# Low parts of the probabilities on VectorE alone, value halves over two steps, and token tiles of 512

### Which function is being tuned?

```python
q_pool = q.reshape(B, H, S // 2, 2, D).mean(axis=3)         # B=4, H=8, S=1152, D=64
scores = scale * q_pool @ k.T;  scores -= max(scores)
attn = exp(scores) / (sum(exp(scores)) + 1e-9)
x = (attn @ v)                                              # laid out as 2304 tokens x 512
x = silu(x @ w_in) @ w_out                                  # 512 -> 2048 -> 512
a, b = x @ w1, x @ w2                                       # 512 -> 1024, twice
out = ((a * b) @ w3) @ w_out2                               # 1024 -> 1024 -> 512
```

### Which lines change?

- VectorE subtracts the low part of every unit from PSUM, and GpSimd none. `pF` is gone, and the rings of `pH` and `pL` have four buffers where they had three.
- The second half of a unit's `values` is held back by one step of the unit loop, but for the end of each output half (the steps where the unit's number in its half is 1 and 2).
- The 15 blocks of the maximum stand at steps 17, 0 and 2 to 14, where they stood at 17 and 0 to 13. VectorE reduces a block ahead of the unit's subtraction, where it did so behind it.
- The dense blocks take tiles of 512 tokens, four and a last one of 256, where they had six of 384. Their loops are unrolled, and the output of the gate has one full-precision buffer for two.
- Other work of VectorE and GpSimd (`v_hi`, `w_hi`, `w_lo`, `sum_q`) moves by a step, and the scratch space for dynamic DMA is set to 4096 bytes.

```diff
-    RING = 3
+    ITEM_STEP = {17: 0, 0: 1, **{s: s for s in range(2, ITEMS)}}
+    RING = 4
     assert NC == 9 and Q <= 1024 and KW <= 512 and ITEMS == QT * KB == 15
 
-    TILE = 384
-    TILES = TOK // TILE
+    TILE = 512
+    TILES = -(-TOK // TILE)
+    assert TILES % 2 == 1 and 3 <= TILES and TILE <= 512
...
-            pF = [sb(f"pF{r}", [2, HALF], F32, st) for r in range(2)]
             pH = [sb(f"pH{r}", [2, HALF], F32R, st) for r in range(RING)]
             pL = [sb(f"pL{r}", [2, HALF], F32R, st) for r in range(RING)]
...
+        for j in (1, 0):
             xH[j] = sb(f"xH{j}", [KC, TILE], F32R, ffn)
             xL[j] = sb(f"xL{j}", [KC, TILE], F32R, ffn)
+            if j == 1:
+                with ExitStack() as st:
+                    fstage = [sb(f"fstage{r}", [FOLDW], F32, st) for r in range(2)]
...
-            gF = [sb(f"gF{r}", [TILE], F32, st) for r in range(2)]
+            gF = sb("gF", [TILE], F32, st)
...
-        LO_POOL = (ALL - 1) // RING
-        LO_DVE = ALL - LO_POOL
-
-        def by_pool(n):
-
-            return n % RING == RING - 1 and n != ALL - 1
-
-        def lo_done(n):
-
-            pools = min((n + 1) // RING, LO_POOL)
-            return (pL_pool, pools) if by_pool(n) else (pL_dve, n + 1 - pools)
+        def span(t):
+
+            return slice(t * TILE, min(TOK, (t + 1) * TILE))
+
+        def width(t):
+
+            return slice(0, min(TILE, TOK - t * TILE))
+
+        def item_at(p, s):
+
+            if s < 0:
+                return item_at(p - 1, s + UNITS) if p > 0 else None
+            if p == 0 and s < 2:
+                return 1, s
+            if s not in ITEM_STEP:
+                return None
+            into = p + (2 if s == UNITS - 1 else 1)
+            return (into, ITEM_STEP[s]) if into < PAIRS else None
...
-            def p_lo(n):
-                pool.wait_ge(pF_ready, n + 1)
-                pool.wait_ge(pH_ready, n + 1)
-                need(pool, pv_done, 2 * (n - RING + 1))
-                r = n % RING
-                pool.tensor_tensor(pL[r][:], pF[n // RING % 2][:], pH[r][:].bitcast(F32), ALU.subtract
-                                   ).then_inc(pL_pool, 1)
 
             def w_lo(i):
...
-                p_lo(n + 2)
                 v_lo(p, 2)
-                w_lo(p)
-                p_lo(n + 5)
                 if more2:
                     sum_q(p + 2)
-                p_lo(n + 8)
+                w_lo(p)
                 if more2:
                     q_lo(p + 2, 0)
-                p_lo(n + 11)
                 if not first:
-                    normalize(p - 1, 1, lo_done(n + 11))
+                    normalize(p - 1, 1, (qL_ready, 2 * (p + 2) + 1) if more2 else (winL_ready, p + 1))
                 if more2:
                     k_lo(p + 2, 0)
                 if not first:
                     normalize(p - 1, 0, (normalized, 2 * p - 1))
-                p_lo(n + 14)
                 if more2:
                     k_lo(p + 2, 1)
                 if more:
                     v_lo(p + 1, 0)
-                if by_pool(n + 17):
-                    p_lo(n + 17)
-            normalize(PAIRS - 1, 1, lo_done(ALL - 4))
+            normalize(PAIRS - 1, 1, (normalized, 2 * (PAIRS - 1)))
...
-                if by_pool(n):
-                    need(act, pL_pool, n // RING - 1)
-                    act.activation(pF[n // RING % 2][:], scores, ACT.Exp, scale=SCALE).then_inc(pF_ready, 1)
-                else:
-                    act.activation(scores, scores, ACT.Exp, scale=SCALE).then_inc(pF_ready, 1)
+                act.activation(scores, scores, ACT.Exp, scale=SCALE).then_inc(pF_ready, 1)
...
-            x_hi(0, 0, xH_ready, (h_ready, 0))
+            x_hi(0, 1, xH_ready, (h_ready, 0))
...
-            def silu(n, r):
+            def silu(n, r, w):
                 act.wait_ge(h_ready, n + 1)
-                need(act, gL_ready, n - 1)
-                act.activation(gF[r][:], hbank[r], ACT.Silu).then_inc(silu_done, 1)
+                need(act, gL_ready, n)
+                act.activation(gF[:, w], hbank[r][:, w], ACT.Silu).then_inc(silu_done, 1)
                 act.wait_ge(silu_done, n + 1)
                 need(act, g_used, n - 1)
-                act.copy(gH[r][:], gF[r][:]).then_inc(gH_ready, 1)
+                act.copy(gH[r][:, w], gF[:, w]).then_inc(gH_ready, 1)
...
-                    if n > 0 and not by_pool(n - 1):
+                    item = item_at(p, u - 1)
+                    if u == 17 and more:
+                        place_odd(p + 1)
+                    if item is not None:
+                        take_max(*item)
+                    if u == 15 and more:
+                        reduce_max(p + 1)
+                    if n > 0:
                         p_lo(n - 1)
-                    if u == 0 and more:
-                        take_max(p + 1, 0)
-                    if u == 0 and not first:
-                        v_hi(p, 1)
-                    if u == 3:
-                        v_hi(p, 2)
-                    if u == 5 and not first:
-                        guard_sums(p - 1)
-                    if u == 6 and not first:
-                        recip(p - 1)
-                    if u == 6:
-                        w_hi(p)
                     if u == 15 and more:
-                        v_hi(p + 1, 0)
-                    if u < ITEMS - 1 and more:
-                        take_max(p + 1, u + 1)
-                    if u == ITEMS - 1 and more:
-                        reduce_max(p + 1)
-                    if u == ITEMS and more:
                         negate_hi(p + 1)
                         negate_lo(p + 1)
-                    if u == ITEMS + 1 and more:
-                        place_odd(p + 1)
+                    if u == 1 and not first:
+                        v_hi(p, 1)
+                    if u == 4:
+                        v_hi(p, 2)
+                    if u == 6 and not first:
+                        guard_sums(p - 1)
+                    if u == 7 and not first:
+                        recip(p - 1)
+                    if u == 7:
+                        w_hi(p)
+                    if u == 16 and more:
+                        v_hi(p + 1, 0)
...
-                if n >= 2:
-                    pe.wait_ge(*((pF_ready, n - 1) if by_pool(n - 2) else lo_done(n - 2)))
+                need(pe, pL_dve, n - 1)
...
-                    pe.wait_ge(*lo_done(n))
+                    pe.wait_ge(pL_dve, n + 1)
...
-            pe.wait_ge(m_placed_even, 2)
-            pe.wait_ge(m_placed_odd, 1)
-            score_max(1, 0)
 
             for p in range(PAIRS):
                 for u in range(UNITS):
                     n = UNITS * p + u
-                    item = (p + 1, u + 1) if u < ITEMS - 1 else (p + 2, 0) if u == UNITS - 1 else None
-                    if item is not None and item[0] >= PAIRS:
-                        item = None
-                    evacuated = u in (LAG, NC + LAG)
-                    early = item is None and n >= LAG and not evacuated
-                    if early:
+                    item = item_at(p, u)
+                    if u % NC == 1 and n > LAG:
+                        values(n - LAG - 1, 1)
                         values(n - LAG, 0)
+                        if item is not None:
+                            score_max(*item)
+                        score_t(p, u)
+                        values(n - LAG, 1)
+                        continue
+                    if u == LAG and item is not None:
+                        score_max(*item)
                     score_t(p, u)
-                    if u == ITEMS + 1 and p + 1 < PAIRS:
+                    if u == NC + LAG and item is not None:
+                        score_max(*item)
+                    if u == 16 and p + 1 < PAIRS:
                         turn_max(p + 1)
-                    if u == UNITS - 1 and item is not None:
-                        pe.wait_ge(m_placed_even, 2 * (p + 2))
-                        pe.wait_ge(m_placed_odd, p + 2)
-                    if n >= LAG and not early and not (evacuated and item is not None):
+                    if u % NC != LAG:
+                        if n > LAG:
+                            values(n - LAG - 1, 1)
+                        if u == UNITS - 1 and item is not None:
+                            pe.wait_ge(m_placed_even, 2 * (p + 2))
+                            pe.wait_ge(m_placed_odd, p + 2)
+                        if item is not None:
+                            score_max(*item)
+                    if n >= LAG:
                         values(n - LAG, 0)
-                    if item is not None:
-                        score_max(*item)
-                    if n >= LAG and evacuated and item is not None:
-                        values(n - LAG, 0)
-                    if n >= LAG:
-                        values(n - LAG, 1)
-            for n in range(ALL - LAG, ALL):
-                values(n, 0)
-                values(n, 1)
```

(98 more changed lines are left out.)

### What did one profiled run look like?

The page is one execution under the profiler, slowest core; times in us unless marked ns, Lnnn a source line. Parts: engine busy times, 40 slices in busy tenths (PEclk is TensorE's granted clock), DMA queues, the critical chain, the costliest instruction groups (busy, mean ns, idle before and its releaser), DMA issues.

```text
span 1392.1 us, 27745 instructions
## 1 busy us (share of the span) xinstructions
PE 1319.0 (95%) x11568; PEld 1270.8 (91%) x11568; DVE 589.2 (42%) x931; ACT 610.7 (44%) x1174; POOL 341.0 (24%) x294
## 2 busy tenths in 40 slices
PE   6999999999999999988999999999999999999998
PEld 5888888888888888878999999999998999999998
DVE  6666666666666666633311111111126322222211
ACT  3666666666666666665423222222225322211211
POOL 4455555555565555441000000000000000000000
PEclk9999999999999999999999999999999999999999
DMA  3122222212211221102200000000107000000000
GB/s 130 43 69 69 69 69 69 69 38 67 68 53 53 67 69 52 35 18 62 61 1 1 1 1 0 1 2 7 39 1 257 1 23 1 23 24 0 23 23 23
DMA packets 25834, 58.65 MB, mean 42 GB/s; under 512 B 7152, under 2 KB 10352, under 8 KB 25712
## 3 DMA queue, kind: packets, MB, share of 16 engines
q1 hardware_dynamic: 25712, 56.91, 12.7%
HBM read 52.04 MB, written 4.79 MB: 41 GB/s over the span
## 4 chain that ended last, share of the span: by engine, by line
PE 75%; issue 9%; POOL 7%; ACT 5%; DVE 3%; DMA 1%; POOLq 0%; DVEq 0%; SPq 0%; ACTq 0%
PE psum L873 18%; PE psum L874 18%; PE psum L875 18%; PE psum L940 10%; PE psum L890 6%; POOL pL L401 5%; PE psum L919 4%; DVE mx L672 2%; ACT pH L477 2%; POOL vL L393 2%; PE psum L921 1%; ACT psum L482 1%; ACT tmpA L497 0%; ACT mrow L489 0%; ACT tmpB L498 0%
## 5 line engine op out<-in xcount | busy, mean ns | idle before, releaser
L672 DVE TENSOR_REDUCE mx<-psum 128x2 f32<-128x768 f32 x240 | 229.1, 958 | 155.7 <-PE psum L890 155.6
L477 ACT ACTIVATE pH<-psum 128x576 fp32r<-128x576 f32 x288 | 188.7, 655 | 212.9 <-PE psum L921 212.6
L940 PE MATMUL psum<-pH,vH 64*128 64x288 f32 x1152 | 192.8, 313 | 44.8 <-POOL pL L401 35.7
L802 DVE TENSOR_TENSOR gL<-gF,gH 128x384 fp32r<-128x384 f32 x96 | 53.6, 558 | 309.4 <-ACT gH L568 309.4
L940 PEld LDWEIGHTS psum<-pH,vH 64*128 64x128 f32 x1152 | 118.5, 184 | 69.0 <-POOL pL L401 43.7
L940 PE MATMUL psum<-pH,vL 64*128 64x288 f32 x1152 | 180.4, 291 | 0.0
L940 PE MATMUL psum<-pL,vH 64*128 64x288 f32 x1152 | 180.1, 291 | 0.0
L401 POOL TENSOR_TENSOR pL<-pF,pH 128x576 fp32r<-128x576 f32 x95 | 134.9, 1420 | 136.5 <-ACT pF L480 136.5
L706 DVE TENSOR_TENSOR pL<-psum,pH 128x576 fp32r<-128x576 f32 x193 | 144.8, 750 | 54.9 <-ACT psum L482 54.9
L565 ACT ACTIVATE gF<-psum 128x384 f32<-128x384 f32 x96 | 47.2, 492 | 267.1 <-PE psum L875 267.0
L874 PE MATMUL psum<-xL,winH 128*128 128x384 f32 x384 | 128.8, 335 | 1.6 <-issue 1.6
(11 more groups left out here) (96 smaller groups left out, 2819.1 us busy)
## 6 DMA issues: line engine op xcount, KB each, us to landing
qraw<-in_qT SPq DMA_DIRECT2D x16, 576.0 KB, 4.0
kraw<-in_kT SPq DMA_DIRECT2D x16, 576.0 KB, 3.8
vraw<-in_v SPq DMA_DIRECT2D x16, 576.0 KB, 3.7
rsums<-recips SPq DMA_DIRECT2D x32, 144.0 KB, 3.0
outT<-oS SPq DMA_DIRECT2D x6, 768.0 KB, 3.5
wstage<-in_w_in SPq DMA_DIRECT2D x16, 256.0 KB, 4.2
fstage<-in_w3T SPq DMA_DIRECT2D x8, 512.0 KB, 4.6
w12stage<-in_w SPq DMA_DIRECT2D x8, 512.0 KB, 4.6
```

Of the source, the lines that this page charges most:

```text
L477: act.activation(pH[r][:], scores, ACT.Exp, scale=SCALE).then_inc(pH_ready, 1)
L672: dve.tensor_reduce(mx[:, qt, :, kb], bank[:, :, 0:KW], AX.X, ALU.max).then_inc(max_taken, 1)
L802: dve.tensor_tensor(gL[r][:], gF[r][:], gH[r][:].bitcast(F32), ALU.subtract).then_inc(gL_ready, 1)
L940: last = pe.matmul(obank[hd], vals[own(rows_of), c, hd:hd + 2, :].rearrange("p e d -> p (e d)"), probs[own(rows_of), hd, :], start=(c == 0 ...
```

### What were the times without the change?

| | |
|---|---|
| time, median of 3 runs | 1394.36 us (1393.01 to 1394.84) |
| the profiled execution: time, span | 1393.86 us, 1392.1 us |
| granted TensorE clock, mean | 0.996 |
| PE busy | 1319.0 us (95%) |
| DVE busy | 589.2 us (42%) |
| ACT busy | 610.7 us (44%) |
| POOL busy | 341.0 us (24%) |
| largest wait of PE: L940 for POOL's `pL` (L401) | 35.7 us, 34 times |
| attention, first dense block, fold, second dense block | about 0 to 643, 643 to 1040, 1040 to 1090, 1090 to 1392 us |

### What did the forecast say?

TensorE was taken to set the attention's pace, though not at its own rate, losing some 5.6 us per pair. Saving 56 us over 15.5 pairs and 2 in the dense stages gave 1394 - 56 - 2 = 1336 us, range 1316 to 1368.

### Faster or slower?

Faster: a run takes 3.6% less time than it did.

The changed kernel takes 1343.4 us as the median of 4 runs (1342.9 to 1345.7), against 1394.6 us before: 0.9638 of it, with a 95% interval of 0.9622 to 0.9655, or 51 us less.

The account below looks back on a forecast made before the run.

Parts of the forecast that it names:

- loses 5.6 us of 38.1 per pair of heads: Attention: a pair takes about 38.1 us, its matmuls with small turns about 32.5, so some 5.6 us are lost.
- the wait for them: Attention: TensorE's largest named wait, 35.7 us over the run, is for low parts from GpSimd.
- VectorE's room: Attention: six more subtractions raise VectorE from 25.2 to 29.7 us per pair, below 32.5; a unit's 1.71 fits TensorE's 1.83.
- about 2 us lost per pair, so 34.5 us: Attention after the change: about 2 us stay lost, a pair takes 34.5 us, 3.6 saved.
- The evacuation of the output halves: Attention: it gets tighter, as ScalarE still has two exponentials to do when it comes; no size of its own.
- the half pair's 2 us: Attention: the half in the 15.5 pairs over which 3.6 us each were counted, about 56 us together.
- The dense blocks: 2 us predicted: Dense stages: matmuls go from 694 to 690 us, about 4 less, less perhaps 2 for the last tile; 2 counted.
- The step of a 384-column matmul was taken as 0.172 us: Dense stages: 0.172 us per 384-column matmul, giving 694 us for 4,032 matmuls before.
- The 256-column step of 0.118: Dense stages: straight-line estimate of 0.118 us from the 384- and 512-column steps, used for 672 matmuls.
- 2 us for the narrow last tile: Dense stages: perhaps 2 us of the gain lost, as the last tile's short steps hide less of the gate's chain.
- 56 + 2 us: Whole kernel: 56 us saved in the attention pairs and 2 in the dense stages, from 1394 to 1336 us.
- The other side: Attention: VectorE becomes the limit, a pair costs 39.5 us, time near 1414 us; slower by over 0.2% had chance 0.08.

### Why was the prediction nearly right in its total, and where its terms were wrong?

**What bounds the kernel.** The prediction said that TensorE sets the pace in the attention but loses 5.6 us of 38.1 per pair of heads. That held: a pair took 38.25 us, with 32.2 us of matmuls, so 6.1 were lost.

**The main cause of the result.** The change brought 51 us (1394.6 to 1343.4). With only VectorE taking over GpSimd's subtractions, and all else as before, the kernel took 1363.5 us: 30 us of the 51. With, beside it, tiles of 512 and all the rest of the change but TensorE's new order, it took 1349.6 us: another 14 us, of which the dense blocks show 13 (752.7 us with tiles of 384 in loops, 739.8 with tiles of 512 unrolled). TensorE's new order brought the last 6.

**Why GpSimd's low parts were late.** The prediction counted the wait for them as what the change removes, and left open why they were late. The larger wait, 1.3 us per pair in the trace, was not GpSimd's speed but its queue: a low part stood behind the work on a weight slice that waited for VectorE. With these two swapped in the kernel before, and GpSimd keeping its third, it took 1369.1 us, 24.5 less, and TensorE waited 15.2 us for GpSimd and not 35.7. In the changed kernel with GpSimd's third back behind a good queue the time was 1337.6 us, 6 us below the change itself; with the slice ahead of the low part it was 1403.1. So moving the subtraction to VectorE worked mostly because it took the low parts out of that queue: 24.5 of its 30 us come by the swap alone, and only the rest is left for GpSimd's own speed. The Trainium skill, page "Perfetto Trace Analysis", section "Tensor Engine Instruction (MATMUL, LD_WEIGHTS)", says of VectorE, ScalarE and GpSimd that they are strict first-in, first-out. The trace agrees: GpSimd was idle 5.1 us ahead of the weight slice, and for the last 1.3 of them a ready low part stood behind it. The Trainium skill, page "GPSIMD Engine Reference", section "Engine selection", puts GpSimd at about half VectorE's speed for two inputs. The trace agrees, with 1,420 against 750 ns for the subtraction (GpSimd reading SBUF, VectorE PSUM). By that rule alone the third would never go to GpSimd; the run at 1337.6 us shows otherwise where nobody waits for it.

**VectorE's room.** Predicted: 29.7 us of work per pair, and it just fits. Measured: 112.7 of 140 us busy, 29.3 us per pair of 36.4. Right; TensorE waited 0.42 us per pair for its low parts, and almost none for its reductions (1.3 us in all). That it was the reduction's new place which helped is only likely: with VectorE alone in the old order those waits grew from 0.8 to 1.3 us per pair, and with VectorE's new order but TensorE's old one they came to 3.8 us in all, where VectorE alone in the old order had 11.7. The ring of four, the blocks' new steps and the tiles differ between these two kernels as well.

**The step that failed: "about 2 us lost per pair, so 34.5 us".** It was 4.2 us lost and 36.4 us. Two things were mis-sized. The evacuation of the output halves, which the prediction named but gave no term of its own, costs 1.8 us per pair: in the second step of a half the scores come behind two value halves (at the middle of a pair behind a block too), so ScalarE has both writes of an exponential left when it should copy. With the scores made first there, and nothing else changed, the kernel took 1319.2 us and a pair 34.7. And 2.0 us per pair are lost without a named wait, at switches from one kind of matmul to another; they were 2.3 before, so the change left most of them. So the pairs gave 1.9 us each and not 3.6, 27.9 us over fifteen. The last pair, which has no blocks to hide behind, gave 5.7, more than the half pair's 2 us that was counted; with VectorE alone taking the subtractions it gave 2.9.

**The dense blocks: 2 us predicted, 14 measured.** The direction was right and the size off by seven. The step of a 384-column matmul was taken as 0.172 us from a count of records in a window; from start to start it is 0.1733, as nine steps of the kernel before show:

```profile
900.13 0.33 PE L873 MATMUL psum<-xH,winH 128*128 128x384 f32 x1
...
901.69 0.33 PE L873 MATMUL psum<-gH,woH 128*128 128x384 f32 x1
```

Over 4,032 matmuls that alone is 5 us: the matmuls fall from 698.8 to about 690 us, by 9 and not 4. The 256-column step of 0.118 was a fair estimate; measured, nine steps take 1.08 us:

```profile
979.76 0.28 PE L842 MATMUL psum<-gH,woH 128*128 128x256 f32 x1
...
980.84 0.28 PE L842 MATMUL psum<-xH,winH 128*128 128x256 f32 x1
```

The prediction took off 2 us for the narrow last tile, whose short steps were to hide less of the gate's chain (activation, rounding, low part). In the trace one chunk of that tile started 0.2 us late and the first matmul of the last product 0.5 us late, where it was 0.4 us late before. The others were on time. And the prediction missed a stall that the loops had. TensorE in the kernel before, where the loop over tiles turns:

```profile
903.60 0.34 PE L875 MATMUL psum<-gH,woL 128*128 128x384 f32 x1
904.59 0.44 PE L873 MATMUL psum<-xH,winH 128*128 128x384 f32 x1 [0.65 <-issue]
...
905.73 0.34 PE L873 MATMUL psum<-xH,winH 128*128 128x384 f32 x1
907.69 0.69 PE L874 MATMUL psum<-xL,winH 128*128 128x384 f32 x1 [1.62 <-issue]
```

The two stalls are 0.8 and 1.8 us, the view calls them "issue", and the next matmul starts 0.3 us late, 2.9 us in all. Behind them the granted clock fell:

```profile
908.00:910.00 2.00, 2.00 (x7) 2.00 (x7) 0.00 (x0) 0.31 (x1) 0.00 (x0) 0.50 0.03 8
```

TensorE was busy 1.38 of the 3 us from 905 to 908. Then the clock was 0.50, the level of 1.2 GHz, and a step took 0.32 us until 910.4, another 1.1 us. So the loop's turn cost 4.0 us in this trace. The unrolled loops of the changed kernel show neither. The kernel with tiles of 384 and loops, but VectorE alone, shows the stalls again (0.5 and 1.6 us of idle time) and no fall of the clock. The loops alone were not unrolled in a run. The matmuls' 9 us and the turn's 4 make 13 of the 14; the last one is mostly the end, 5.6 us from the start of the last matmul before and 4.4 after. The Trainium skill, page "Runtime: NRT & Kernel Launch", section "Instruction fetch mechanics", says that a taken branch to a page of instructions that isn't loaded stalls on its fetch. The stall's place agrees, and at 905.1 us, between the two stalls, the trace has a packet of 16 KB on the queue for instructions; whether TensorE waited for that packet is not shown.

**The sum.** 56 + 2 us were predicted, 34 + 14 came in the traces (48.2 us of span). The total of 1336 us was only 7 us too low because a term too large and a term too small nearly met, and that was luck. The other side, VectorE as the limit at 1414 us, did not happen.

### What carries over to other kernels?

Before moving work off an engine because it is late there, read that engine's own timeline for whether it was computing or standing in its queue at a wait for something else: moving one call brought 24.5 us here, moving the work 30. Where an order on TensorE changes, follow what each neighbour still has in its queue when TensorE comes back to it, for the reordering brought 6 us and one more moved call 24. A step that is multiplied by thousands is taken from start to start of several instructions, not from a count of records.

### What did the runs show of the hardware?

- One matmul stream: 384 columns took 0.1733 us per step, 512 took 0.227 and 256 took 0.120. That is columns / 2.4 GHz plus about 13 ns at a granted clock of 1.00, so wider tiles save by their number alone.
- A value half directly behind the other half of its unit, whose sum it waits for, starts about 0.26 us late, and the matmul behind it 0.1 us. No named wait shows it; in the changed kernel the first part came to 7.1 us over 14 pairs.
- Two queue orders that differ by one call gave 1337.6 and 1403.1 us, and in the slower the mean granted clock was 0.985 against 0.998. Of the extra 65.5 us, 46.7 are the waits in the profile, and about 15 are matmuls at a granted clock of 0.50 (1.2 GHz): ten stretches of some 3 us, as from 83.2 to 86.5 us, where TensorE had stood still for 2.9 us just before. Three pairs with the same wait kept a clock of 1.00.
- The turn of a TensorE loop in the dense blocks cost 4.0 us once in the kernel before: 2.9 us of stalls, and 1.1 us at a granted clock of 0.50 behind them.
